# Attention and two expert layers on one core: raw pairs in buffers of their own, loads placed anew, full-size matmul tiles

### Which function is being tuned?

```python
scores = scale * np.matmul(q, k.transpose(0, 1, 3, 2))
cum = np.cumsum(np.maximum(s, 0.0), axis=-1)
bias = -(cum[:, :, :, None] - cum[:, :, None, :])
scores = np.where(causal, -1000000000.0, scores + np.minimum(bias, 0.0))
attn = np.exp(scores - np.max(scores, axis=-1, keepdims=True))
out = np.matmul(attn / (np.sum(attn, axis=-1, keepdims=True) + 1e-09), v)
# then, on the 2304 tokens of 512 columns:
h = x @ w_in                      # 1024 columns
solu = h * softmax(h)
x = (normalize(solu) * g_ln) @ w_out
h = np.maximum(np.maximum(x @ w1, x @ w2), x @ w3)   # 768 columns
out = h @ w_out2
```

### Which lines change?

The raw q and k get a buffer `raw` of their own, two pairs deep, and GpSimd writes the low parts from it into `split`. The load of a raw pair no longer waits on SyncE for the copies out of `split` (GpSimd waits for them instead, before it writes the high parts); it is issued three pairs ahead, behind the refill of the first head rather than ahead of it. In a refill, the rows of cumulative sums are loaded before the three copies and not after them. At the start the same rows are issued before the low copies of head 0, and ScalarE makes the negated cumulative sums in VectorE's place. All matmuls and transposes that used 64 rows or 64 columns use 128; two memsets and a full-width `v` chunk cover the added part. The transposes of group 1 wait themselves for the low parts of the head before; the scores of the first chunk no longer do. Another parameter sets the size of a DMA scratch area.

```diff
+            raw = sb(a, "raw", [P, 2, 2, S])
...
             def load_qk(pair, pb):
 
-                sp.dma_start(split[:, pb, 2:4, :], qkT[bass.ds(pair, 1)].rearrange("a p i s -> (a p) i s")).then_inc(qk_loaded[pb], 16)
+                sp.dma_start(raw[:, pb, :, :], qkT[bass.ds(pair, 1)].rearrange("a p i s -> (a p) i s")).then_inc(qk_loaded[pb], 16)
...
             copy_high(0, 0)
+            sp.wait_ge(cum_ready, 2)
+            for h in range(2):
+                rows = setup[h:h + 1, :, :].rearrange("a (r i) s -> a r i s", i=2)
+                sp.dma_start(f32(oper[h][D:D + 4, 2:4, :]), rows).then_inc(oper_loaded[h], 16)
             sp.wait_ge(k0_lo_ready, 1)
             sp.wait_ge(q0_lo_ready, 1)
             copy_low(0, 0)
-            sp.wait_ge(cum_ready, 1)
-            for h in range(2):
-                rows = setup[h:h + 1, :, :].rearrange("a (r i) s -> a r i s", i=2)
-                sp.dma_start(f32(oper[h][D:D + 4, 2:4, :]), rows).then_inc(oper_loaded[h], 16)
             copy_high(1, 0)
             copy_low(1, 0)
+            load_qk(2, 0)
...
-            def reload_qk(pair, pb):
-
-                sp.wait_ge(oper_loaded[0], pair * 64 - 64)
-                sp.wait_ge(oper_loaded[1], pair * 64 - 64)
-                load_qk(pair, pb)
...
                 sp.wait_ge(scores_done, 3 * (t - 1))
+                load_aux(t, h)
                 copy_high(h, pb)
                 copy_low(h, pb)
-                load_aux(t, h)
...
             def reload_pair(pair, pb, known=None):
-                if known is None or known + 2 < PAIRS:
-                    reload_qk(pair + 2, pb)
                 if known == 0:
                     sp.wait_ge(aux_stored, 16)
                 refill(pair + 1, 0, 1 - pb)
+                if known is None or known + 3 < PAIRS:
+                    load_qk(pair + 3, 1 - pb)
                 if known != 0:
                     reload_v(2 * pair + 1, 1)
                 refill(pair + 1, 1, 1 - pb)
...
             def score_pass(o, k0, k1, c, par, m0=0):
 
 
-                cols = slice(first_of(c), first_of(c + 1))
+                cols = slice(first_of(c), first_of(c) + P)
...
-                elif g >= 2:
+                elif g >= 2 or known != 1:
                     pe.wait_ge(pt_lo_done, 4 * (t - 1) + g - 1)
...
-                    mm = pe.transpose(ps[0:k, GBANK[g], P * n:P * n + q], probs[1 - par][0:q, o:o + k], ident[0:q, 0:q])
+                    mm = pe.transpose(ps[:, GBANK[g], P * n:P * (n + 1)], probs[1 - par][:, o:o + P], ident[:, :])
...
-                    pe.matmul(dst, v_hl[par][0:k, j, :], pt_hi[par][0:k, a0:a1], start=(n == 0), stop=False)
-                    mm = pe.matmul(dst, v_hl[par][0:k, j, :], pt_lo[par][0:k, a0:a1], start=False, stop=(n == len(pieces) - 1))
+                    pe.matmul(dst, v_hl[par][:, j, :], pt_hi[par][:, a0:a1], start=(n == 0), stop=False)
+                    mm = pe.matmul(dst, v_hl[par][:, j, :], pt_lo[par][:, a0:a1], start=False, stop=(n == len(pieces) - 1))
...
                     score_pass(SCORES[3], 0, 4 * P - PAD, 3, par, 3 * P - PAD)
-                    if live(known, 1) and known != 1:
-                        pe.wait_ge(pt_lo_done, 4 * (t - 1))
                     score_pass(SCORES[0], 0, P - PAD, 0, par, 0).then_inc(scores_done, 1)
...
             def qk_high(pair, pb):
 
+                for i in range(2):
+                    if not (isinstance(pair, int) and pair < 2):
+                        pool.wait_ge(oper_loaded[i], (pair - 1) * 64)
                 pool.wait_ge(q_scaled, pair)
                 pool.sem_inc(pool_passed, 1)
-                pool.tensor_scalar(split[:, pb, 0:2, :].bitcast(F32R), split[:, pb, 2:4, :], 1.0, 1.0, ALU.mult,
+                pool.tensor_scalar(split[:, pb, 0:2, :].bitcast(F32R), raw[:, pb, :, :], 1.0, 1.0, ALU.mult,
                                    ALU.mult).then_inc(hi_ready, 1)
...
+            act.wait_ge(cum_step, 4)
+            act.activation(ncum_hi, cum_hi, ACT.Copy, scale=-1.0).then_inc(cum_ready, 1)
+            act.wait_ge(cum_step, 5)
+            act.activation(ncum_lo, cum_lo, ACT.Copy, scale=-1.0).then_inc(cum_ready, 1)
...
-            dve.tensor_scalar(ncum_hi, cum_hi, -1.0, None, ALU.mult)
-            dve.wait_ge(cum_step, 5)
-            dve.tensor_scalar(ncum_lo, cum_lo, -1.0, None, ALU.mult).then_inc(cum_ready, 1)
...
-    nc = _bacc.Bacc("TRN2", target_bir_lowering=False, num_devices=1)
+    nc = _bacc.Bacc("TRN2", target_bir_lowering=False, num_devices=1, dynamic_dma_scratch_size=4096)
```

More of the change, by code:

```diff
@@ L59, in attention_and_mlp @@
     GCOLS = [3 * P + PAD, 4 * P, 4 * P, 3 * P]
-    GROWS = [P, P - PAD, P, P]
     QA = 3 * P - PAD
@@ L253, in attention_and_mlp @@
         y_stored = [sem(f"y_stored{i}") for i in range(2)]
-        SCORES = (ps[0:P - PAD, 2, 4 * P - PAD:4 * P], ps[:, 5, 3 * P - PAD:5 * P - 2 * PAD], ps[:, 5, 0:3 * P - PAD],
+        SCORES = (ps[:, 2, 4 * P - PAD:4 * P], ps[:, 5, 3 * P - PAD:5 * P - 2 * PAD], ps[:, 5, 0:3 * P - PAD],
                   ps[:, 2, 0:4 * P - PAD], ps[:, 0:2, 0:HALF])
@@ L368, in _ @@
                     sp.dma_start(stage[:, bass.ds(pair * FF - 2 * FF, FF)], w_in[bass.ds(pair * P - 2 * P, P), :]).then_inc(w_loaded, 16)
-            with sp.Fori(1 + KC // 2, 1 + KC // 2 + FB // 2) as quad:
+            with sp.Fori(1 + KC // 2, FB // 2 + KC // 2) as quad:
                 for i in range(2):
@@ L374, in _ @@
                                  w_out[bass.ds(pair * P - (2 + KC) * P, P), :]).then_inc(w_loaded, 16)
+            for pair in range(KC + FB, KC + FB + 2):
+                reload_pair(pair, pair % 2, pair)
+                i = pair - 2 - KC
+                sp.dma_start(stage[:, KC * FF + i * DM:KC * FF + (i + 1) * DM],
+                             w_out[i * P:(i + 1) * P, :]).then_inc(w_loaded, 16)
             def store_rinv(heads):
@@ L440, in _ @@
             pe.wait_ge(setup_pool, 3)
+            pe.wait_ge(setup_dve, 1)
             def score_pass(o, k0, k1, c, par, m0=0):
-                cols = slice(first_of(c), first_of(c + 1))
+                cols = slice(first_of(c), first_of(c) + P)
                 pe.matmul(o, q_a[par][:, cols], k_a[par][:, k0:k1], start=True, stop=False)
@@ L449, in score_pass @@
                     w = first_of(c + 1) - first_of(c)
-                    mm = pe.matmul(o[:, m0:m0 + w], ident_b[:, 0:w], mask[:, 0:w], start=False, stop=True)
+                    mm = pe.matmul(o[:, m0:m0 + w], ident_b[:, :], mask[:, 0:w], start=False, stop=True)
                 return mm
@@ L463, in turn @@
                     o = chunk_offset(c) + first_of(j)
-                    q = first_of(c + 1) - first_of(c)
-                    k = P if c == 0 else first_of(j + 1) - first_of(j)
-                    mm = pe.transpose(ps[0:k, GBANK[g], P * n:P * n + q], probs[1 - par][0:q, o:o + k], ident[0:q, 0:q])
+                    mm = pe.transpose(ps[:, GBANK[g], P * n:P * (n + 1)], probs[1 - par][:, o:o + P], ident[:, :])
                 mm.then_inc(turned, 1)
@@ L472, in values @@
                     dst = ps[:, bank, o:o + a1 - a0]
-                    k = first_of(j + 1) - first_of(j)
-                    pe.matmul(dst, v_hl[par][0:k, j, :], pt_hi[par][0:k, a0:a1], start=(n == 0), stop=False)
-                    mm = pe.matmul(dst, v_hl[par][0:k, j, :], pt_lo[par][0:k, a0:a1], start=False, stop=(n == len(pieces) - 1))
+                    pe.matmul(dst, v_hl[par][:, j, :], pt_hi[par][:, a0:a1], start=(n == 0), stop=False)
+                    mm = pe.matmul(dst, v_hl[par][:, j, :], pt_lo[par][:, a0:a1], start=False, stop=(n == len(pieces) - 1))
                 mm.then_inc(pv_done, 1)
@@ L497, in slot @@
                     score_pass(SCORES[3], 0, 4 * P - PAD, 3, par, 3 * P - PAD)
-                    if live(known, 1) and known != 1:
-                        pe.wait_ge(pt_lo_done, 4 * (t - 1))
                     score_pass(SCORES[0], 0, P - PAD, 0, par, 0).then_inc(scores_done, 1)
-                elif live(known, 1):
-                    pe.wait_ge(pt_lo_done, 4 * (t - 1))
                 if live(known, 1):
@@ L691, in scale_q @@
                 pool.sem_inc(pool_passed, 1)
-                q = split[:, pb, 3, :]
+                q = raw[:, pb, 1, :]
                 pool.tensor_scalar(q, q, SCALE, 1.0, ALU.mult, ALU.mult).then_inc(q_scaled, 1)
             def qk_high(pair, pb):
+                for i in range(2):
+                    if not (isinstance(pair, int) and pair < 2):
+                        pool.wait_ge(oper_loaded[i], (pair - 1) * 64)
                 pool.wait_ge(q_scaled, pair)
                 pool.sem_inc(pool_passed, 1)
-                pool.tensor_scalar(split[:, pb, 0:2, :].bitcast(F32R), split[:, pb, 2:4, :], 1.0, 1.0, ALU.mult,
+                pool.tensor_scalar(split[:, pb, 0:2, :].bitcast(F32R), raw[:, pb, :, :], 1.0, 1.0, ALU.mult,
                                    ALU.mult).then_inc(hi_ready, 1)
@@ L704, in qk_low @@
```

(35 more changed lines are left out.)

### What did one profiled run look like?

One profiled execution on the slowest core, in us unless ns is written; L12 is line 12 of the kernel. 1 busy time (PEld: TensorE's weight loads), 2 busy tenths in 40 slices (PEclk: granted clock), 3 DMA queues, 4 the chain that ended last, 5 costly groups with the idle time before them and its releaser, 6 DMA issues.

```text
span 827.4 us, 12488 instructions
## 1 busy us (share of the span) xinstructions
PE 777.7 (94%) x4312; PEld 689.3 (83%) x4312; DVE 376.1 (45%) x721; ACT 316.9 (38%) x764; POOL 191.7 (23%) x189
## 2 busy tenths in 40 slices
PE   1997989899899989999999999999999999999997
PEld 1776768777687767889898898998999989999896
DVE  5475656575547757654645345351321313123120
ACT  1576656575557834442434134241211212121111
POOL 4344434656445334322313020000000000000000
PEclk9999979797869999999999999999999999999999
DMA  6879777886857511101060002200001010000101
GB/s 160 205 160 196 172 205 157 178 183 148 190 122 181 124 27 33 39 1 38 30 163 0 0 0 63 91 1 25 13 1 39 1 39 1 13 25 0 38 0 38
DMA packets 59763, 64.14 MB, mean 78 GB/s; under 512 B 22932, under 2 KB 38420, under 8 KB 59700
## 3 DMA queue, kind: packets, MB, share of 16 engines
q1 hardware_dynamic: 59732, 63.74, 32.3%
HBM read 29.99 MB, written 5.38 MB: 43 GB/s over the span
## 4 chain that ended last, share of the span: by engine, by line
PE 75%; DMA 9%; DVE 6%; SPq 6%; ACT 2%; issue 2%; DVEq 0%; ACTq 0%
PE ps L633 9%; PE ps L635 9%; PE ps L634 9%; DMA oper<-aux_dram 8%; PE ps L466 4%; PE ps L565 4%; PE ps L567 4%; PE ps L566 4%; PE ps L474 4%; PE ps L553 3%; PE ps L555 3%; PE ps L554 3%; PE ps L646 3%; PE ps L648 3%; PE ps L647 3%; PE ps L446 3%
## 5 line engine op out<-in xcount | busy, mean ns | idle before, releaser
L635 PE MATMUL ps<-x_lo,w_hi 128*128 (+1 forms) x432 | 144.4, 334 | 0.0
L633 PE MATMUL ps<-x_hi,w_hi 128*128 128x384 f32 x432 | 144.3, 334 | 0.0
L634 PE MATMUL ps<-x_hi,w_lo 128*128 128x384 f32 x432 | 144.3, 334 | 0.0
L1042 DVE TENSOR_REDUCE nmax<-ps 128x1 f32<-128x576 f32 (+4 forms) x160 | 74.1, 480 | 91.3 <-PE ps L450 90.9
L446 PE MATMUL ps<-oper 128*128 128x288 f32 (+2 forms) x192 | 76.7, 402 | 33.1 <-DMA oper<-setup 17.1
L843 ACT ACTIVATE pt_hi<-ps 128x448 fp32r<-128x448 f32 (+3 forms) x128 | 68.3, 555 | 73.5 <-PE ps L466 73.2
L466 PE MATMUL ps<-ident,probs 128*128 128x128 f32 (+2 forms) x480 | 85.9, 311 | 1.5 <-DVE pt_lo L1049 1.0
L833 ACT ACTIVATE probs<-ps,nmax 128x576 f32<-128x576 f32 (+4 forms) x160 | 81.4, 515 | 14.6 <-DVE nmax L1042 14.6
L474 PE MATMUL ps<-pt_hi,v_hl 128*128 128x256 f32 (+3 forms) x256 | 84.1, 347 | 2.1 <-DVE xT L1069 0.4
L1049 DVE TENSOR_TENSOR pt_lo<-ps,pt_hi 128x448 fp32r<-128x448 f32 (+3 forms) x128 | 75.7, 631 | 19.6 <-ACT pt_hi L843 19.1
L633 PEld LDWEIGHTS ps<-x_hi,w_hi 128*128 128x128 f32 x432 | 81.1, 188 | 0.2
(11 more groups left out here) (100 smaller groups left out, 1364.6 us busy)
## 6 DMA issues: line engine op xcount, KB each, us to landing
oper<-split SPq DMA_DIRECT2D x96, 288.0 KB
split<-in_qk_dram SPq DMA_DIRECT2D x16, 576.0 KB, 5.0
rinvB<-rsum_dram SPq DMA_DIRECT2D x24, 192.0 KB, 3.9
stage<-in_moe_w_dram SPq DMA_DIRECT2D x18, 256.0 KB, 4.5
out_dram<-stage SPq DMA_DIRECT2D x18, 256.0 KB, 2.0
v_raw<-in_v_dram SPq DMA_DIRECT2D x32, 128.0 KB, 2.4
stage<-in_moe_w_out_dram SPq DMA_DIRECT2D x14, 256.0 KB, 3.8
stage<-in_moe_w_in_dram SPq DMA_DIRECT2D x4, 512.0 KB, 3.9
```

The source lines that it names most:

```text
L633: pe.matmul(dst, w_hi[f][:, i, c, :], x2_hi[par][:, c, :], start=(c == 0), stop=False)
L634: pe.matmul(dst, w_lo[f][:, i, c, :], x2_hi[par][:, c, :], start=False, stop=False)
L635: mm = pe.matmul(dst, w_hi[f][:, i, c, :], x2_lo[:, c, bass.ds(g * GT, GT)], start=False, stop=(c == KC - 1))
L1042: dve.tensor_reduce(nmax[par][0:first_of(c + 1) - first_of(c), c:c + 1], SCORES[c], AX_XY if c == NCH - 1 else AX_X, ALU.max, negate=True) ...
```

### How long did it take before?

| | before |
|---|---|
| median of 3 runs | 825.36 us (824.93 to 830.76) |
| the profiled execution | 830.07 us, span 827.4 us |
| TensorE matmuls, busy | 777.7 us (94%) |
| VectorE, busy | 376.1 us (45%) |
| ScalarE, busy | 316.9 us (38%) |
| GpSimd, busy | 191.7 us (23%) |
| moved by DMA | 64.14 MB, mean 78 GB/s |

### Did it help?

The edit saved 4.8% of the run time.

The kernel takes 788.38 us (median of 4 runs, 787.83 to 790.43) against 828.06 us before, measured beside it: a ratio of 0.9523, 95% interval 0.9469 to 0.9577. A second set of six runs on another chip gave 789.42 us, ratio 0.9589 (0.9511 to 0.9667). The forecast was 787 us.

What follows compares the result with a forecast made beforehand. The prediction blamed attention's stalls and low clock, with DMA capping the gain: 30 us there, 3 from full rows, 3 from the rest of attention and 2 from the start make 38 us, for 787 us (768 to 812 us).

Steps and rivals of the forecast that it cites:

- Stalls and low clock cost 48 of 200 us; DMA caps the gain at 30: Attention, 50 to 250 us: 1097 matmuls need 152 us, 48 are lost; 34.8 MB at 205 GB/s take 170 us.
- DMA will bind: Attention: the bytes stay, so DMA caps the gain near 30 us, a little more if the queue goes faster.
- The stalls on the first head of a pair should go, and with them the low clock: Attention: operand-copy waits of 14.1 us on a pair's first head should go, and most of the low clock.
- Taking SyncE's wait away and putting the load behind the refill do it: Attention: raw load behind the first head's refill, without SyncE's wait for landed copies, removes the stalls; gain near 30 us.
- Full rows give 3 us, of 8 us that DMA partly hides: Tile changes in attention: 64 ns delay each, four places a head estimated, 8 us, partly hidden; 3 us in the sum.
- The start gives 2 us, the rest of attention 3: Kernel start and attention outside the main term: an earlier start gives 2 us, the rest of attention 3 us.
- The strongest way to be slower, stalls moving to the second head at 830 us: Second head's refill, behind the raw load: stalls only move, low clock stays, 830 us; slower by over 1% given 0.06.

Runs made afterwards that it cites:

- the late weights: The changed kernel with the 2 MB of the first layer's second weights loaded after the last v of attention: 785.69 us, ratio 0.9445.
- the place of the cumulative sums' rows: The changed kernel with the rows of cumulative sums behind the three copies of a refill again: 784.52 us, ratio 0.9423.
- the extra matmuls alone: The changed kernel with 70 extra matmuls on the identity matrix ahead of the first scores: 788.03 us, ratio 0.9567.
- all three together: The changed kernel with 70 extra early matmuls, second weights loaded after attention, and rows of sums last in a refill: 781.41 us, ratio 0.949.

### Why was the prediction right?

The forecast was 787 us and the time 788.38 us (ratio 0.9523, interval 0.9469 to 0.9577). The mechanism held: **the gain is a TensorE that keeps its full clock, because the operand copies of a head no longer queue behind the load of a raw pair (q and k of two heads), which its own buffer lets come early all the same**. From 50 to 250 us the granted clock rose from 0.84 to 1.00 and 1352 matmuls ran in place of 1097. With small tiles and buffers of their own, putting that load behind the copies of the first head and not ahead of them took the kernel from 824.19 to 794.04 us, and the clock from 0.82 to 1.00. Two of the terms were mis-sized, in opposite directions.

- *Stalls and low clock cost 48 of 200 us; DMA caps the gain at 30.* A slot, TensorE's work for one head, is 48 matmuls and takes 6.97 us when TensorE waits for nothing, so the 1097 matmuls needed 159 us and not 152, and 41 us were lost. The 72 matmuls of one 10 us stretch were too high a rate, by the phase of the slot in it. The cap was set too low: it took the 205 GB/s of one stretch for the most that the queue gives, and the changed kernel kept a mean of 210 GB/s from 50 to 212 us. In these 162 us it ran 1096 matmuls and moved 34.1 MB, where 34.8 MB had been reckoned: 38 us gained where 30 were forecast.
- *DMA will bind.* Right. With the same number of operand copies at half their bytes the kernel took 773.37 us, and a slot fell from 7.2 to 6.45 us. The 200 us of the changed kernel close: 1352 / 48 slots of 6.49 us are 183 us, and the waits of TensorE for copies (13.4 us) and for ScalarE (3.7 us) make up the rest.
- *The stalls on the first head of a pair should go, and with them the low clock.* Half right. The waits for copies hardly fell in total, 14.1 us to 13.4 us, but they are eighteen of at most 1.4 us where they were six of up to 4.1 us, and the clock held. What a wait costs here is mostly what follows it: before, 64 us at the low clock went with 14 us of waits. That DMA waits do this is also what the Trainium skill says ("TensorE: Matmul & The Clock Gate", section "HAM oscillation — how this bites in real kernels"); the trace agrees, with 43 matmuls from 220 to 230 us at 0.50, behind a wait of 2.8 us for the operand rows.
- *Taking SyncE's wait away and putting the load behind the refill do it.* Both are needed. The order alone, with the shared buffer, took 822.67 us (ratio 0.9882): the raw values then come late, GpSimd makes its parts late, and TensorE waits ahead of the products with v (four waits, 6.2 us in all) instead of for the copies. Buffers of their own with the load still ahead of the refill, and small tiles, took 824.19 us (ratio 0.9939, interval up to 1.0025). Both together with small tiles took 794.04 us (ratio 0.9564). Full tiles with buffers but without the order took 798.79 us (ratio 0.9602). SyncE's waits go with this: 28.9 us for scores and 10.8 us for landed copies before, none of either after, and 199 GB/s in place of 174. With the buffers but not the order (824.19 us) it stood 39.7 us for scores, and DMA moved 171 GB/s: what the missing wait for landed copies gave back went into waits for scores.
- *Full rows give 3 us, of 8 us that DMA partly hides.* The size before hiding was too low: a slot is 0.48 us shorter with full tiles (6.97 to 6.49 us), 15 us in 32 heads. In the changed kernel they give about 5 us (794.04 us with small tiles), all of it ahead of 50 us, while TensorE is at the low clock; later DMA hides them (1348 and 1352 matmuls in the same 200 us). By themselves, without the change of the loads, they took the time to 807.25 us (ratio 0.9698), which the prediction had no term for: after each stall TensorE was back at full clock sooner, 4.5 us of low clock a wait against 11. The change of the tiles and that of the loads cure the same loss, so their gains of 3.0% and 4.4% make 4.8% and not the sum.
- *The start gives 2 us, the rest of attention 3.* The first matmul starts 1.0 us earlier (16.1 us against 17.1). Outside the 200 us all terms together gave 41.2 - 38 = 3 us where 8 had been forecast. That the sum came out within 2 us is thus partly luck: 8 us too little in one term, 5 us too much in the others.
- *The strongest way to be slower, stalls moving to the second head at 830 us*, did not come. The raw load does lie ahead of that refill now, and the waits there stay short.

Executions of the kernel before spread from 819 to 841 us, those of the changed one from 788 to 791 us. The spread goes with the time at the low clock: the mean clock of the kernel before was 0.973 in an execution of 818.85 us and 0.939 in one of 838.68 us.

Open: why small tiles make the return to full clock later. Four kernels show it. With small tiles, the stretches at the low level behind a wait lasted 7 to 24 us in the kernel before, and three times 24 us with the buffers alone; with full tiles they lasted 3 to 7 us, both with the loads as before and with the raw load ahead of the copies. No run took the rows of the matmuls apart from the shorter slot. The two-deep buffers were always tested together with loads three pairs ahead, and the size of the DMA scratch area never alone; the kernel of 824.19 us had all three, so they are no cause by themselves. Also open is what the late weights and the place of the cumulative sums' rows are worth each; measured beside the changed kernel (789.42 us) were only the extra matmuls alone, at 788.03 us, and all three together, at 781.41 us.

### What carries over to other kernels?

Judge a stall of TensorE by the clock of the stretch behind it and not by its length: six waits of 14 us in all took 41 us, and eighteen of 13 us took hardly more than themselves. On one queue, the transfer that is needed next goes ahead of the one that is needed pairs later, and the second needs a buffer of its own so that nobody waits to issue it; one without the other brought about 1%. When a stall is removed, look for where it went: with the order alone it moved to the products with v. When the queue is full after that, look for bytes that can move to a time when it is idle, since faster matmuls only wait longer; with half the bytes of the copies the kernel took 773.37 us.

### What did the runs show of the hardware?

- The low clock lasts longer than the wait that brings it. In the kernel before, 6 waits of 14.1 us in all from 50 to 250 us went with some 64 us at the low level; with full tiles 8 waits of 22.4 us went with some 36 us. In the changed kernel eighteen waits of up to 1.4 us for the copies cost no clock at all.
- The length of a wait doesn't tell how long the low clock lasts. In the kernel before, the wait of 4.1 us that ended at 80.9 us was followed by some 7 us at the low level (80 to 90 us at 0.66, then 1.00), and one of 2.8 us that ended at 218.9 us by some 24 us.
- A busy TensorE at the low clock doesn't always come back soon. After the stretch from 220 to 230 us of the kernel before, at 0.50 and busy throughout (43 matmuls), came another such, and then the one in which it recovered:

```profile
230.00:240.00 10.00, 10.00 (x41) 7.72 (x40) 5.21 (x11) 5.32 (x16) 5.57 (x6) 0.50 0.35 73
240.00:250.00 10.00, 9.89 (x62) 8.49 (x62) 5.17 (x11) 6.02 (x17) 2.04 (x3) 0.81 0.86 204
```

- The granted clock of a page can be missing at the start: from 17 to 34 us it reads 1.00 in the changed kernel, while the 448-column matmul took 0.72 us and not 0.45.
- With some tiles of 64 rows or columns, 48 matmuls took 6.97 us at full clock, against 6.49 us with full tiles alone. Among the longer ones, the 64-row product with v over 256 columns took 382 ns in the changed kernel with small tiles, and its 128-row neighbours 333 ns; with full tiles alone they took 298 ns.
